# Two staged expert layers behind a recurrence: where weights are halved, who takes the high half of h, and finer waits

### What does this kernel compute?

```python
for t in range(S):
    y[:, :, t] = einsum('bhd,bhde->bhe', r_t, state)
    Sa = einsum('bhde,bhe->bhd', state, a_t)
    state = state * w_t[..., None, :] - einsum('bhd,bhe->bhde', Sa, b_t)
    state = state + einsum('bhd,bhe->bhde', v_t, k_t)
x = y.transpose(0, 2, 1, 3).reshape(3072, 320)
h = maximum(maximum(x @ w1, x @ w2), x @ w3)      # 320 -> 768
x2 = h @ moe_w_out                                # 768 -> 320
u = x2 @ w_in                                     # 320 -> 2048
out = (u * tanh(log1p(exp(u)))) @ moe2_w_out      # 2048 -> 320
```

### What was edited?

The 12 pieces of w_in2 move from the first two passes into slots 0 to 8 of the third, through three places of their own that leave h's part of the room free; the 18 pieces of w1, w2 and w3 are loaded through five places of 384 columns (before: four of 512), 6 in the pass ahead of the loop as before, and 6 in each of the first two passes of the loop, in every other slot. The first h waits for those 18 only, the first up product for all 30. The raw output-weight chunks of the start are loaded and halved later in the third pass.

The high half of h is now copied by ScalarE from the finished h, one tile later; before, VectorE took the maximum twice. GpSimd's low half follows it, also a tile later. The first x2, the copies of x2, the copies of the output rows and the stores wait by tile and no longer for a whole stage. GpSimd scales chunk 0's k after the rest of the constants. TensorE makes 22 products of the identity with itself, which nobody reads, before the first real one.

```diff
@@ -35,7 +35,8 @@
 HR = 2
-RAW, RAWN = 4, 512
+RAW, RAWN = {"w1": 5, "w2": 5, "w3": 5, "w_in2": 3}, {"w1": 384, "w2": 384, "w3": 384, "w_in2": 512}
 HROWS = (0, C)
...
@@ -172,21 +173,31 @@
         wide_weights = {"w1": w1, "w2": w2, "w3": w3, "w_in2": wi2}
-        PIECES = [(n, k, slice(at, at + w)) for n, w in (("w1", 384), ("w2", 384), ("w3", 384), ("w_in2", RAWN))
-                  for k in range(KT) for at in range(0, cols[n], w)]
+        PIECES = [(n, k, slice(at, at + w)) for n, w in RAWN.items() for k in range(KT) for at in range(0, cols[n], w)]
+        NARROW = sum(n != "w_in2" for n, _, _ in PIECES)
+        def place(x):
+            name = PIECES[x][0]
+            n = x - (NARROW if name == "w_in2" else 0)
+            return n, n % RAW[name], RAW[name]
         def staged(x):
-            at = x % RAW * RAWN
-            return room[:, at:at + PIECES[x][2].stop - PIECES[x][2].start]
+            name, _, cs = PIECES[x]
+            at = place(x)[1] * RAWN[name] + (HR * NT if name == "w_in2" else 0)
+            return room[:, at:at + cs.stop - cs.start]
         def landed(x):
-            return sum(2 if PIECES[i][1] == 2 else 1 for i in range(x % RAW, x + 1, RAW))
+            n, i, k = place(x)
+            return (raw2_landed if x >= NARROW else raw_landed)[i], sum(2 if PIECES[y][1] == 2 else 1 for y in range(x - n + i, x + 1, k))
         def chunk(kind, u, m):
             return u * CH + (m if kind == "x2" else M1 + m)
-        CUT_AT = [(-1, i) for i in range(10, 16)] + [(g, i) for g in range(2) for i in range(1, 13)]
+        CUT_AT = [(-1, i) for i in range(10, 16)] + [(g, i) for g in range(2) for i in (1, 3, 5, 7, 9, 11)]
+        CUT_AT += [(2, i) for i in (0, 1, 1, 2, 3, 3, 4, 5, 5, 6, 7, 8)]
         assert len(CUT_AT) == len(PIECES)
...
@@ -281,10 +294,11 @@
                 rows = REST if k == 2 else PB
-                if x >= RAW:
-                    sp.wait_ge(lo_cut, x - RAW + 1)
+                n, _, k_ = place(x)
+                if n >= k_:
+                    sp.wait_ge(lo_cut, x - k_ + 1)
                 for r0 in (0, REST) if k == 2 else (0,):
-                    sp.dma_start(staged(x)[r0:r0 + rows, :], wide_weights[name][k * PB:k * PB + rows, at]).then_inc(raw_landed[x % RAW], 16)
+                    sp.dma_start(staged(x)[r0:r0 + rows, :], wide_weights[name][k * PB:k * PB + rows, at]).then_inc(landed(x)[0], 16)
             def load_chunk(n):
@@ -304,13 +318,19 @@
             def run(kind, g, x):
-                if kind == "cut" and 0 < x <= len(PIECES) - RAW:
-                    load_raw(x + RAW - 1)
-                if kind == "xs" and g == 0:
+                if kind == "cut" and place(x)[0] > 0:
+                    ahead = x + place(x)[2] - 1
+                    if ahead < len(PIECES) and (ahead >= NARROW) == (x >= NARROW):
+                        load_raw(ahead)
+                if (kind, g) == ("c", 2):
+                    sp.wait_ge(lo_cut, NARROW)
+                    for n in range(RAW["w_in2"]):
+                        load_raw(NARROW + n)
+                if (kind, g, x) == ("h", 0, (4, 0)):
                     sp.wait_ge(lo_cut, len(PIECES))
                         load_chunk(n)
-                if (kind, g, x) == ("h", 0, (2, 0)):
+                if (kind, g, x) == ("x2", 0, (0, 0)):
                     for n in range(WS, WS + 2):
@@ -335,9 +355,9 @@
                 if kind == "store":
-                    sp.wait_ge(e4, g * TT + TT)
                     r0 = (g // (UNITS // BP)) * 2 * S + (g % (UNITS // BP)) * PB
                     for t in range(TT):
+                        sp.wait_ge(e4, g * TT + t + 1)
                         sp.dma_start(out[r0 + t * S:r0 + t * S + PB, :], yo[:, t, :]).then_inc(stored, 16)
...
@@ -414,10 +434,11 @@
             def run(kind, g, x):
-                if kind == "scale":
+                if kind == "scale" and (g, x) != (0, 3):
                     scale(g, x)
                     rest_of_constants()
+                    scale(0, 3)
                 if kind == "n":
@@ -428,19 +449,23 @@
                     pool.tensor_tensor(w_lo[name][:, k, at], staged(x), w_hi[name][:, k, at], ALU.subtract).then_inc(lo_cut, 1)
-                if (kind, g, x) == ("h", 0, (1, 0)):
+                if (kind, g, x) == ("h", 0, (5, 2)):
                     for n in range(WS):
                         low_chunk(n)
-                if kind == "h" and x[1] == 2:
-                    n = g * M1 + x[0]
-                    pool.wait_ge(e1, n + 1)
-                    pool.tensor_tensor(hl[:, x[0], :], h_t[:, n % HR, :], hh[:, x[0], :], ALU.subtract).then_inc(hl_ok, 1)
+                if kind == "h" and x[1] == 0 and x[0] > 0:
+                    low_h(g, x[0] - 1)
+                if kind == "x2" and x[0] == 0:
+                    low_h(g, M1 - 1)
                 if kind == "up":
                     low_chunk(chunk(kind, g, x[0]) + WS)
+            def low_h(u, m):
+                pool.wait_ge(hh_ok, u * M1 + m + 1)
+                pool.tensor_tensor(hl[:, m, :], h_t[:, (u * M1 + m) % HR, :], hh[:, m, :], ALU.subtract).then_inc(hl_ok, 1)
             def low_chunk(n):
@@ -596,7 +621,7 @@
                     if n == 0:
-                        pe.wait_ge(lo_cut, len(PIECES))
+                        pe.wait_ge(lo_cut, NARROW)
                         pe.wait_ge(x_cut, u * KT + KT)
@@ -608,20 +633,23 @@
                 if kind == "x2":
-                    if m == 0:
-                        pe.wait_ge(e1, u * M1 + M1)
                     pe.wait_ge(hl_ok, u * M1 + m + 1)
                         f = slice(t * PB, min(t * PB + PB, DM))
+                        if m == 0:
+                            pe.wait_ge((e1c, e1m, e1)[t], u * M1 + M1)
                         for i, (w_, h_) in enumerate(((wh, hh), (wl, hh), (wh, hl))):
                                                      start=(m == 0 and i == 0), stop=(m == M1 - 1 and i == 2))
+                        if m == M1 - 1 and t < KT - 1:
+                            final.then_inc(p2, 1)
                     final.then_inc(p_c, 1)
                         pe.wait_ge(e2, u * KT + KT)
+                        pe.wait_ge(lo_cut, len(PIECES))
                     elif m > 1:
@@ -636,10 +664,19 @@
                                                      start=(m == 0 and i == 0), stop=(m == M2 - 1 and i == 2))
+                        if m == M2 - 1 and t < TT - 1:
+                            final.then_inc(p4, 1)
                     final.then_inc(p_c, 1)
+            def keep_busy(n):
+                for _ in range(n):
+                    nc.tensor.matmul(bank[7][:, 0:PB], ident[:, :], ident[:, :], start=True, stop=True)
             def run(kind, g, x):
                 if kind == "ready":
+                    pe.wait_ge(s_const, 2)
+                    keep_busy(22)
                     pe.wait_ge(s_const, NC_FIRST)
@@ -701,7 +738,7 @@
                     name, k, at = PIECES[x]
-                    act.wait_ge(raw_landed[x % RAW], 16 * landed(x))
+                    act.wait_ge(landed(x)[0], 16 * landed(x)[1])
                     copy(w_hi[name][:, k, at], staged(x)).then_inc(hi_cut, 1)
@@ -718,18 +755,29 @@
                 copy(wh[:, n % WS, :], wr[:, n % WR, :]).then_inc(wh_ok, 1)
+            def high_h(u, m):
+                act.wait_ge(e1, u * M1 + m + 1)
+                copy(hh[:, m, :], h_t[:, (u * M1 + m) % HR, :]).then_inc(hh_ok, 1)
             def experts(kind, u, m, j):
                 if kind == "h" and j == 0:
-                    if (u, m) == (0, 1):
+                    if m > 0:
+                        high_h(u, m - 1)
+                    if (u, m) == (0, 5):
                         for n in range(WS):
                 if kind == "x2":
+                    if m == 0:
+                        high_h(u, M1 - 1)
                     if m == M1 - 1:
-                        act.wait_ge(p_c, u * CH + M1)
                         for t in range(KT):
+                            if t < KT - 1:
+                                act.wait_ge(p2, u * (KT - 1) + t + 1)
+                            else:
+                                act.wait_ge(p_c, u * CH + M1)
                             half = slice(0, PB if t < 2 else REST)
@@ -745,8 +793,11 @@
                     if m == M2 - 1:
-                        act.wait_ge(p_c, u * CH + CH)
                         for t in range(TT):
+                            if t < TT - 1:
+                                act.wait_ge(p4, u * (TT - 1) + t + 1)
+                            else:
+                                act.wait_ge(p_c, u * CH + CH)
                             copy(yo[:, t, :], bank[P_DOWN[t]][:, 0:DM]).then_inc(e4, 1)
@@ -877,8 +928,6 @@
                     h, o = h_t[:, (u * M1 + m) % HR, :], bank[P_E[(3 * m + j) % 3]][:, 0:NT]
-                    if j == 2:
-                        nc.vector.tensor_tensor(hh[:, m, :], o, h, ALU.max)
```

(20 more changed lines are left out.)

### What does the profiler show before the change?

How to read it: one execution, slowest core, us unless ns; L and a number is a source line. 1 busy time by engine, 2 the same in 40 slices (tenths; PEclk the granted TensorE clock), 3 DMA queues, 4 the chain that set the end, 5 groups by cost and what they waited for, 6 DMA issues and landing times.

```text
span 1198.5 us, 50340 instructions
## 1 busy us (share of the span) xinstructions
PE 1132.5 (94%) x22344; PEld 1063.2 (89%) x22344; DVE 585.1 (49%) x1034; ACT 593.0 (49%) x1420; POOL 624.2 (52%) x703
## 2 busy tenths in 40 slices
PE   4677999999999999999999999999999999999998
PEld 3666999989999999998989999999999999999888
DVE  5665634644654643553563573464454465453120
ACT  2554365356355445545536535535635545545525
POOL 6654357257257356456446535625725725634737
PEclk9877999999999999999999999999999999999999
DMA  4553234142333333332323314313324233311312
GB/s 135 150 161 93 53 103 115 45 113 80 86 98 83 93 88 82 99 91 75 106 56 107 107 47 114 114 45 104 85 74 109 80 89 94 87 50 46 83 55 67
DMA packets 111064, 106.78 MB, mean 89 GB/s; under 512 B 51712, under 2 KB 93952, under 8 KB 110848
## 3 DMA queue, kind: packets, MB, share of 16 engines
q1 hardware_dynamic: 110848, 103.56, 31.3%
HBM read 95.65 MB, written 3.93 MB: 83 GB/s over the span
## 4 chain that ended last, share of the span: by engine, by line
PE 86%; DVE 5%; POOL 2%; DMA 2%; issue 1%; ACT 1%; SPq 0%; DVEq 0%; ACTq 0%; POOLq 0%
PE bank L592 35%; PE bank L460 19%; PE bank L637 14%; PE bank L619 6%; PE bank L484 3%; PE bank L477 3%; DVE t_b L815 2%; PE bank L500 2%; PE bank L490 2%; PE bank L566 2%; POOL w_in_lo L430 1%; PE bank L538 1%; DVE hh L881 1%; DVE room L882 1%; DMA room<-w 1%
## 5 line engine op out<-in xcount | busy, mean ns | idle before, releaser
L447 POOL TENSOR_TENSOR wl<-room,wh 128x320 fp32r<-128x320 f32 x264 | 236.5, 900 | 46.5 <-ACT wh L658 44.8
L441 POOL TENSOR_TENSOR gl<-room,gh 128x256 fp32r<-128x256 f32 x192 | 147.8, 772 | 131.5 <-ACT room L744 130.9
L815 DVE TENSOR_TENSOR t_b<-bank,level 128x512 bf16<-128x512 f32 x120 | 82.6, 688 | 231.7 <-PE bank L460 231.7
L437 POOL TENSOR_TENSOR hl<-room,hh 128x256 fp32r<-128x256 f32 x72 | 52.3, 726 | 258.8 <-DVE room L882 258.7
L658 ACT ACTIVATE wh<-room 128x320 fp32r<-128x320 f32 x264 | 124.0, 470 | 121.9 <-PE bank L637 47.0
L658 ACT ACTIVATE x_b<-bank 128x512 bf16<-128x512 f32 x120 | 71.7, 598 | 147.3 <-PE bank L460 146.0
L744 ACT ACTIVATE gh<-bank 128x256 fp32r<-128x256 f32 x192 | 73.9, 385 | 100.8 <-PE bank L592 100.2
L592 PE MATMUL bank<-x_hi,w_hi 128*128 128x256 f32 x648 | 118.5, 291 | 5.2 <-issue 3.8
L637 PE MATMUL bank<-wh,gh 128*128 128x320 f32 x384 | 122.0, 318 | 0.0
L637 PE MATMUL bank<-wl,gh 128*128 128x320 f32 x384 | 118.3, 308 | 0.0
L637 PE MATMUL bank<-wh,gl 128*128 128x320 f32 x384 | 118.2, 308 | 0.0
(11 more groups left out here) (122 smaller groups left out, 2632.4 us busy)
## 6 DMA issues: line engine op xcount, KB each, us to landing
room<-wo SPq DMA_DIRECT2D x264, 160.0 KB, 2.3
st<-bk SPq DMA_DIRECT2D x24, 512.0 KB, 4.5
dec<-wdec SPq DMA_DIRECT2D x24, 260.0 KB, 2.9
ak<-a_in SPq DMA_DIRECT2D x48, 128.0 KB, 4.2
r<-rv_in SPq DMA_DIRECT2D x24, 256.0 KB, 3.5
v<-rv_in SPq DMA_DIRECT2D x24, 256.0 KB, 3.1
tv<-vt_in SPq DMA_DIRECT2D x48, 80.0 KB, 2.7
vu<-vt_in SPq DMA_DIRECT2D x48, 80.0 KB, 2.8
```

Of the source, the lines that this page charges most:

```text
L437: pool.tensor_tensor(hl[:, x[0], :], h_t[:, n % HR, :], hh[:, x[0], :], ALU.subtract).then_inc(hl_ok, 1)
L441: pool.tensor_tensor(gl[:, n % M2 % GT, :], gr[:, n % GR, :], gh[:, n % M2 % GT, :], ALU.subtract).then_inc(gl_ok, 1)
L447: pool.tensor_tensor(wl[:, n % WS, :], wr[:, n % WR, :], wh[:, n % WS, :], ALU.subtract).then_inc(wl_ok, 1)
L815: nc.vector.tensor_tensor(t_b[:, :, :], pt(P_T), wide(level_mask[x]), ALU.mult).then_inc(e_t, 1)
```

### What were the times without the change?

| what | value |
|---|---|
| median of 3 runs | 1204.45 us (1200.22 to 1206.61) |
| the profiled execution's own time | 1200.18 us |
| its span | 1198.5 us |
| TensorE matmul busy | 1132.5 us (94%) |
| VectorE busy | 585.1 us (49%) |
| ScalarE busy | 593.0 us (49%) |
| GpSimd busy | 624.2 us (52%) |
| mean granted TensorE clock | 0.986 |

### What was predicted before the run?

Past 135 us TensorE was taken to set the pace, almost without a gap, leaving gains at the front, joints and end. Terms: -8.5 - 2 + 1.5 = -9 us, or about 1195 us, range 1187 to 1203.

### Did it help?

The edit hardly moved the run time (-0.40%).

The changed kernel takes 1197.53 us (median of 19 runs, 1192.42 to 1203.34), the kernel before 1202.35 us on the same chips (19 runs, 1199.41 to 1207.38). The ratio is 0.9960, with a 95% interval of 0.9948 to 0.9972: 4.8 us faster.

The account below looks back on a forecast made before the run.

Parts of the forecast that it names:

- 8.5 us won at the front: First two preparation passes of the loop: each falls to about 28.5 us from 33.2 and 32.3, saving 4.7 and 3.8 us.
- 2 us won at the joints between the expert stages and at the end: Last group of tokens and kernel end: waits by third and the earlier store together save 2 us.
- 1.5 us lost in the third pass: Third pass: 12 w_in2 pieces in slots 0 to 8, ahead of ScalarE's and GpSimd's preparation steps, cost 1.5 us.
- No gain or loss from the 22 identity products: Before 9.78 us: the products lie in TensorE's idle time, cost nothing, and no gain is counted.
- three places that turn over too slowly: Third pass, opposing case: 9 later pieces each hold ScalarE and GpSimd 2 us more; 1212 us; slower given 0.09.
- Waits by third: Last group of tokens: the 1.7 us TensorE stands between x2 products and next up product should halve.
- The earlier store: Very end of the kernel: storing earlier should give 1 us.
- The hand-over of the high half: Groups before the last: moving h's high half from VectorE to ScalarE is about even, as other products fill gaps.

### Why was the prediction right in its range and too large in its gain?

The forecast was 1195 us, 9 us less than before, made up of 8.5 us won at the front, 2 us won at the joints between the expert stages and at the end, and 1.5 us lost in the third pass. The time measured was 1197.5, inside the range of 1187 to 1203; the gain measured was 4.8, about half. That the time came so near is in part luck. The kernel before came out at 1202.35 on 19 runs, 2.1 below the three runs that the forecast started from, which hid half of the miss, and the range was so wide that no change at all would have been inside it. The likeliest outcome by the forecast, faster by over 0.5% at a chance of 0.70, was not the one measured: 0.4%, to which it had given 0.21.

**The main cause of the outcome.** The moved halving of the weights, forecast at 7 us net, brought far less. With it as the only change the ratio to the kernel before was 0.9994 (0.9976 to 1.0011), 0.8 us; with everything but it the ratio was 0.9978 (0.9964 to 0.9992), 3.0 us, which leaves about 2 us for it beside the rest. Halving 6 weight pieces instead of 12 in each of the first two passes did bring the first expert product 7.1 us forward (101.49 us against 108.58), but the 12 pieces put into the third pass lose 3 us of that again: TensorE's idle time there rose from 4.7 to 8.9 us. With those 12 cuts and their loads left out it was 4.7 again, and the ratio was 0.9933 (0.9906 to 0.9960) instead of 0.9960.

**The two passes at the front come down to 28.5 us each, 8.5 us won: the mechanism held, the size nearly.** They took 28.7 and 29.5 us, 7.3 us less. Waits for halved pieces and their loads left the chain there.

**No gain or loss from the 22 identity products: nothing else was shown, but it is open.** They lay in idle time (1.58 to 9.15 us). They made the first preparation products fast (1.10 us against 1.99), but by 13.45 us TensorE was at its lower clock level again, and the slow stretch then lasted longer than without them (sixteen products took 0.64 us at 28.47, without them 0.44 at 29.40). The pass ahead of the loop took 28.2 us against 27.3 before. Without the products the ratio was 0.9968 (0.9950 to 0.9985) against 0.9960, which leaves room for a loss of 1.6 us as for a gain of 3.5.

**The third pass costs 1.5 us: mis-sized, and this is the first step that failed.** It cost 3.0 us in the trace, 4.2 of idle time less 1.1 of busy time at a better clock. The prediction took three places that turn over too slowly as the danger. With the nine later loads left out altogether the idle time still was 7.9 us of 8.9, so the turnover was a quarter. The rest is that ScalarE (0.63 us a piece) and GpSimd (1.3 us a piece) do the cuts in order, between the other things that TensorE waits for (x_b, a copy that a preparation product reads, the copies of h and the low halves): with the cuts gone too, those waits went. In the second of the two passes at the front TensorE was idle for more than a quarter of the time anyway (21.4 us busy of the 30 from 70 to 100 before the change); in the third it is nearly full, and each held copy is seen.

**Waits by third halve the 1.7 us between x2 and up in the last group: this step failed outright.** The wait was 1.7 us after as well, and 1.6 to 2.8 us in the five other kernels that have the finer waits. In the changed kernel ScalarE stood until 1160.15 us at an output-weight chunk that was still being loaded, and started the copies of x2 at 1160.53, when all of x2 was done. A finer wait brings nothing where the engine that would use it is held by an earlier instruction. The wait ahead of x2, 0.9 us before, is gone instead, which the prediction had not named.

**The earlier store gives 1 us: about right.** From the last matmul's end to the end of the span the kernel before took 3.6 us and the one with only the halving moved 3.5; the five others that have the earlier store took 2.7 to 2.8. The changed kernel's own trace is the exception, with 4.5: its two stores landed in 2.8 us (median) instead of 1.8, so that trace shows nothing of the gain.

**The hand-over of the high half is even: right in its size.** With VectorE doing it again the ratio was 0.9955 (0.9939 to 0.9972), no difference that the runs can tell. The reason given, that other products fill the gaps, holds only in part: 6.2 us of waits for t_b, a tile of the recurrence that VectorE writes, went, and 6.9 us of waits for the first low weight chunk of x2, which GpSimd writes, came.

What stays open, first: where the 3.0 us of all but the halving lie. Its trace shows 0.9 us less ahead of the last x2, 0.9 less at the end and 0.7 more between x2 and up, 1.1 in all. That trace took 2.3 us more than its kernel's median (1201.12 against 1198.80) and that of the kernel before 2.2 less than its own, so the traces can't place the rest. Second: why the halving alone was worth so little (0.8 us, where its trace ends 1.9 ahead and 7.1 less 3.0 would be 4). Its third pass lost 3.7 us to idle time, much like the changed kernel's, and 2.3 us more to products at a low clock, which there fell on the experts' dense work. Across the eight kernels TensorE's busy time in that pass goes roughly with the clock: 44.9 and 45.1 us at 0.97, 46.2 to 47.1 from 0.94 to 0.91, 48.5 at 0.89, 49.2 at 0.86. When a slow stretch falls on dense work it is paid in full; what decides where it falls was not isolated, and one trace of each kernel can't tell it from chance. The kernel without reloads has the slowest third pass of all and is no slower than the changed one.

### What carries over to other kernels?

Work that is moved out of a stage in which the main engine idles, into one in which it is full, must be judged by where it stands in the order of the engines that do it: a copy of 0.6 us, and more so one that waits for its load, holds every copy behind it. Before a wait is made finer, look at what the engine that waits is doing at that moment. And when one wait is taken away by passing an operation to another engine, look for the wait that the new place makes: here the two were nearly the same size (6.2 us gone, 6.9 us new).

### What did the runs show of the hardware?

The experts' first 24 products took 5.46 us in the kernel before and 4.59 in the changed one; the same 24 took 3.02 us later on, in both. Before, the granted clock was 0.50 from 108.6 to 114.0 us, the lower of TensorE's two levels (1.2 and 2.4 GHz), and 1.00 in the later 3.02 us. In the changed kernel it was 0.73, 0.50 and 0.63 over the three thirds of the stretch, so both levels had a part. TensorE stood idle for 3.8 and 3.9 us just ahead of them.

A granted clock of 1.00 at the start of a trace can't be trusted. From 15 to 25 us the kernel without the identity products shows 1.00 and the changed kernel 0.50, and sixteen products take 0.63 us in both, where they take 0.44 at full clock. The durations tell the level. In the kernel without the products the column first leaves 1.00 after 35 us, though sixteen products had gone from 0.63 us to 0.44 by 29.40. The Trainium skill, TensorE: Matmul & The Clock Gate, Part 1, says that the throttled state is the default and that activity releases it. The traces agree: the first preparation products took 1.99 us after an idle start and 1.10 after 7.6 us of identity products.

TensorE also stopped for 0.4 to 1.9 us at a time with no cause in the profile, none to four times between 170 and 1100 us of a trace, once with 24 products in 4.56 us behind it instead of 3.
